# Attention: q beside k in one fp32 transpose, operands put together by on-chip transfers, products over causal columns only

### What is the reference?

```python
# 32 heads: q, k, v are [4, 8, 576, 64], f is [4, 8, 576]
scores = (q @ k^T) / 8
cum = cumsum(log(clip(f, 1e-4, 1)))
scores = where(causal, -1e9, scores + cum[:, None] - cum[None, :])
attn = softmax(scores)                       # rows of 576
x = (attn @ v)  ->  [2304, 512]
x = (sigmoid(x @ w_gate) * (x @ w_val)) @ w_out      # d_ff 1536
out = elu(x @ w2_in) @ w2_out                        # d_ff 2048
```

### What does the change do?

The raw q and k of a head now lie side by side in SBUF, 64 columns each, and one fp32 transpose of a 128-column block turns both. ScalarE writes the high part of the transposed block from PSUM, and VectorE the low part. Two on-chip transfers put q's high and low parts one above the other in a third slot, and after these have landed two more put k's parts into the freed rows. `qkt` has four buffers in place of two, operands are made two heads ahead, and the first score product and the value products lose the columns that the causal mask makes zero.

```diff
-        qkt = carve(2 * 3 * S).rearrange("p (r a s) -> p r a s", r=2, a=3)
+        qkt = carve(4 * 3 * S).rearrange("p (r a s) -> p r a s", r=4, a=3)
         v2 = carve(4 * QT * P).rearrange("p (r t n) -> p r t n", r=4, t=QT)
 
-        q2 = acts[:, 0:2 * QT * P].rearrange("p (r t n) -> p r t n", r=2, t=QT)
-        k2 = carve(2 * QT * 3 * D).rearrange("p (r t n) -> p r t n", r=2, t=QT)
+        raw_qk = raw[:, 0:8 * QT * D].rearrange("p (r h t a d) -> p r h t a d", r=2, h=2, t=QT, a=2)
+        raw_v = raw[:, 8 * QT * D:].rearrange("p (r h t d) -> p r h t d", r=2, h=2, t=QT)
 ...
+            def q_side(h, r):
+
+                sp.wait_ge(s_qkhi, 2 * h + 2)
+                sp.wait_ge(s_qklo, 2 * h + 2)
+                for a in range(2):
+                    sp.dma_start(qkt[a * D:(a + 1) * D, r, 2, :].bitcast(F32), qkt[0:D, r, a, :].bitcast(F32)
+                                 ).then_inc(s_qside, 16)
+
+            def k_side(h, r):
+
+                sp.wait_ge(s_qside, 32 * h + 32)
+                for a in range(2):
+                    sp.dma_start(qkt[0:D, r, a, :].bitcast(F32), qkt[D:P, r, 1 - a, :].bitcast(F32)
+                                 ).then_inc(s_kside[r % 2], 16)
 
 ...
+            for h in range(2):
+                q_side(h, h)
+                k_side(h, h)
 ...
             def step(s, c, i):
+                if within(s, 0, NH - 3):
+                    q_side(s + 2, (c + 2) % 4)
                 if within(s, 0, NH - 3):
                     sp.wait_ge(s_max, 5 * s + 5)
                     load_decay(s + 2, c % 2)
+                    k_side(s + 2, (c + 2) % 4)
 ...
-            def cut_qk(h, n, c):
-
-                slot, hh = c // 2 % 2, c % 2
-
-                loads, turned = at_hand(pool, 96 * (n // 2) + (32, 96)[slot]), at_hand(pool, 4 * h - 4)
-                pool.wait_ge(s_const, 4)
-                if isinstance(h, int) and h == 0:
-                    pool.wait_ge(s_first, 64)
-                else:
-                    pool.wait_ge(s_raw[slot], loads)
-                if within(h, 2, NH):
-                    pool.wait_ge(s_qt, turned)
-                hi(q2[:, hh, :, 0:D], raw[:, slot, 0, hh]).then_inc(s_qkhi, 1)
-                hi(k2[:, hh, :, 0:D], raw[:, slot, 1, hh]).then_inc(s_qkhi, 1)
-                hi(k2[:, hh, :, 2 * D:3 * D], raw[:, slot, 1, hh]).then_inc(s_qkhi, 1)
 ...
-            def qt_copy(h, r, m):
-
-                act.wait_ge(s_qt, 4 * h + m + 1)
-                if m < 3:
-                    nc.scalar.copy(qkt[:, r, m, 0:FULL * P], q_bank(m)).then_inc(s_qta, 1)
-                else:
-                    nc.scalar.copy(qkt[:, r, :, FULL * P:S],
-                                   q_bank(m)[:, 0:3 * REST].rearrange("p (a n) -> p a n", a=3)
-                                   ).then_inc(s_qta, 1)
+            def qk_hi(h, r, m):
+
+                act.wait_ge(s_qt, 2 * h + m + 1)
+                cols = (slice(0, FULL * P), slice(FULL * P, S))[m]
+                nc.scalar.copy(qkt[:, r, 0, cols], q_bank(m)[:, 0:(FULL * P, REST)[m]]).then_inc(s_qkhi, 1)
 ...
-            def cut(h, c, a):
-
-                slot, hh = c // 2 % 2, c % 2
-                x = (q2, k2)[a][:, hh]
-                dve.wait_ge(s_qkhi, 3 * h + (1, 3)[a])
-                cut_lo(x[:, :, D:2 * D], raw[:, slot, a, hh], x[:, :, 0:D]).then_inc((s_qlo, s_klo)[a], 1)
-
-            def qt_copies(h, r):
-
-                dve.wait_ge(s_qt, 4 * h + 3)
-                nc.vector.tensor_copy(qkt[:, r, 2, 0:FULL * P], q_bank(2)).then_inc(s_qtd, 1)
+            def qk_lo(h, r, m):
+
+                dve.wait_ge(s_qkhi, 2 * h + m + 1)
+                cols = (slice(0, FULL * P), slice(FULL * P, S))[m]
+                cut_lo(qkt[:, r, 1, cols], q_bank(m)[:, 0:(FULL * P, REST)[m]], qkt[:, r, 0, cols]
+                       ).then_inc(s_qklo, 1)
 ...
-            def qk_turn(h, r, m, wait):
-
-                dst = q_bank(m).bitcast(F32R)
-                src = [q2[:, r], k2[:, r, :, 0:P], k2[:, r, :, D:D + P]]
+            def qk_turn(h, n, c, m, wait):
+
+                dst, slot, hh = q_bank(m), c // 2 % 2, c % 2
                 if m == 0:
-                    pe.wait_ge(s_qlo, h + 1)
-                if m == (1 if isinstance(h, int) and h == 0 else 0):
-                    pe.wait_ge(s_klo, h + 1)
+                    loads = at_hand(pe, 96 * (n // 2) + (32, 96)[slot])
+                    if isinstance(h, int) and h == 0:
+                        pe.wait_ge(s_first, 64)
+                    else:
+                        pe.wait_ge(s_raw[slot], loads)
                 if wait is not None:
-                    n = at_hand(pe, wait[1])
-                    if m == 3:
-                        pe.wait_ge(s_cast, 3)
-                    pe.wait_ge(wait[0], n)
-                if m < 3:
+                    free = at_hand(pe, wait[1])
+                    pe.wait_ge(s_cast, 3)
+                    pe.wait_ge(wait[0], free)
+                if m == 0:
                     for t in range(FULL):
-                        last = nc.tensor.transpose(dst[:, t * P:(t + 1) * P], src[m][:, t], ident_r[:, :])
+                        last = nc.tensor.transpose(dst[:, t * P:(t + 1) * P],
+                                                   raw_qk[:, slot, hh, t].rearrange("p a d -> p (a d)"),
+                                                   ident[:, :])
                 else:
-                    for a in range(3):
-                        last = nc.tensor.transpose(dst[:, a * REST:(a + 1) * REST],
-                                                   src[a][0:REST, FULL], ident_r[0:REST, 0:REST])
+                    last = nc.tensor.transpose(dst[:, 0:REST],
+                                               raw_qk[0:REST, slot, hh, FULL].rearrange("p a d -> p (a d)"),
+                                               ident[0:REST, 0:REST])
                 last.then_inc(s_qt, 1)
 
-            def scores(s, r, t):
+            def scores(s, c, t):
+                r = c % 4
                 if t == 0:
-                    pe.wait_ge(s_qta, 3 * s + 3)
-                    pe.wait_ge(s_qtd, s + 1)
+                    done = at_hand(pe, 32 * ((s - c % 2) // 2) + 32)
+                    pe.wait_ge(s_cast, 3)
+                    pe.wait_ge(s_kside[c % 2], done)
                 if t < 2:
                     if within(s, 1, NH):
                         pe.wait_ge(s_max, 5 * s - 1 + t)
                 elif t >= 3:
                     pe.wait_ge(s_max, 5 * s + (1, 3)[t - 3])
                 rows = ROWS[t]
-                qs = qkt[:, r, 0, t * P:t * P + rows]
+                qs = qkt[:, r, 2, t * P:t * P + rows]
                 if t < FULL:
-                    n = max(WIDTH[t], 256)
+                    n = WIDTH[t]
                     o = ps[:, S_BANK + t % 3, 0:n]
                     nc.tensor.matmul(o, qs, qkt[:, r, 1, 0:n], start=True, stop=False)
-                    nc.tensor.matmul(o, qs, qkt[:, r, 2, 0:n], start=False, stop=False)
+                    nc.tensor.matmul(o, qs, qkt[:, r, 0, 0:n], start=False, stop=False)
                     last = nc.tensor.matmul(o[:, t * P:(t + 1) * P], ident_b[:, :], mask_b[:, :],
                                             start=False, stop=True)
                 else:
@@ -1025,7 +1019,7 @@
                         o = ps[0:REST, S_BANK + 1 + a, 0:HALF]
                         cols = slice(a * HALF, (a + 1) * HALF)
                         nc.tensor.matmul(o, qs, qkt[:, r, 1, cols], start=True, stop=False)
-                        nc.tensor.matmul(o, qs, qkt[:, r, 2, cols], start=False, stop=a == 0)
+                        nc.tensor.matmul(o, qs, qkt[:, r, 0, cols], start=False, stop=a == 0)
                     last = nc.tensor.matmul(o[:, HALF - REST:HALF], ident_b[0:REST, 0:REST],
                                             mask_b[0:REST, 0:REST], start=False, stop=True)
                 last.then_inc(s_score, 1)
@@ -1056,57 +1050,60 @@
                     pe.wait_ge(s_o, 2 * h - 1 + g)
                 pe.wait_ge(s_ptlo, 5 * h + (2, 5)[g])
                 for b in range(keys):
+                    q0 = max(0, b * P - g * QA)
                     for a in range(2):
-                        last = nc.tensor.matmul(ps[:, O_BANK + g, 0:cols], v2[:, c % 4, b, :],
-                                                parts[a][:, b, :], start=b == 0 and a == 0,
+                        last = nc.tensor.matmul(ps[:, O_BANK + g, q0:cols], v2[:, c % 4, b, :],
+                                                parts[a][:, b, q0:cols], start=b == 0 and a == 0,
 ...
+                feeds = within(s, 0, NH - 3)
                 older = within(s, 2, NH + 1)
                 done = 5 * s - 5
 
                 def score(t):
                     if within(s, 0, NH - 1):
-                        scores(s, c % 2, t)
+                        scores(s, c, t)
 
                 def operand(m):
-                    if more:
-
```

(93 more changed lines are left out.)

17 lines of the change are left out of this document (3 added, 14 removed).

### What does the profiler show before the change?

One profiled execution on the slowest core, in us unless ns is written; L12 is line 12 of the kernel. 1 busy time (PEld: TensorE's weight loads), 2 busy tenths in 40 slices (PEclk: granted clock), 3 DMA queues, 4 the chain that ended last, 5 costly groups with the idle time before them and its releaser, 6 DMA issues.

```text
span 1115.9 us, 18776 instructions
## 1 busy us (share of the span) xinstructions
PE 1099.6 (99%) x6560; PEld 1029.4 (92%) x6560; DVE 541.4 (49%) x1312; ACT 428.3 (38%) x1087; POOL 215.9 (19%) x361
## 2 busy tenths in 40 slices
PE   6999999999999999999999999999999999999998
PEld 5888888889999999999999999999999999999997
DVE  7888888896852212122122256553433334343333
ACT  5999999983212212112122121232323223232222
POOL 6677777784001001001010000000000000000000
PEclk9999999999999999999999999999999999999999
DMA  6455555566432002020020034300101010010000
GB/s 157 123 142 135 130 138 136 140 178 188 127 95 85 1 10 76 1 87 1 1 85 1 1 113 132 115 19 1 57 1 57 1 41 16 0 56 0 29 1 29
DMA packets 107741, 75.46 MB, mean 68 GB/s; under 512 B 60768, under 2 KB 93536, under 8 KB 107680
## 3 DMA queue, kind: packets, MB, share of 16 engines
q1 hardware_dynamic: 107680, 74.62, 23.6%
HBM read 55.65 MB, written 18.95 MB: 67 GB/s over the span
## 4 chain that ended last, share of the span: by engine, by line
PE 97%; DVE 1%; SPq 1%; issue 1%; ACT 0%; DMA 0%; POOL 0%; DVEq 0%
PE ps L1133 20%; PE ps L1135 19%; PE ps L1134 19%; PE ps L1205 18%; PE ps L1060 6%; PE ps L1044 5%; PE ps L998 3%; PE ps L1019 2%; PE ps L1020 2%; PE ps L1001 1%; PE ps L1021 1%; PE ps L1027 1%; PE ps L1028 1%; SPq L326 0%; PE ps L1029 0%
## 5 line engine op out<-in xcount | busy, mean ns | idle before, releaser
L1205 PE MATMUL ps<-weights,hid 128*128 128x512 f32 x864 | 213.5, 391 | 0.7 <-DVE hid L767 0.7
L1205 PEld LDWEIGHTS ps<-weights,hid 128*128 128x128 f32 x864 | 160.7, 188 | 28.9 <-DVE hid L767 1.1
L1133 PE MATMUL ps<-acts_odd,weights 128*128 128x384 f32 x480 | 161.6, 337 | 0.8 <-issue 0.8
L1134 PE MATMUL ps<-acts_odd,weights 128*128 128x384 f32 x480 | 161.5, 336 | 0.0
L1133 PE MATMUL ps<-acts,weights 128*128 128x384 f32 x480 | 161.0, 335 | 0.4 <-DVE acts L767 0.4
L1135 PE MATMUL ps<-acts_odd,weights 128*128 128x384 f32 x480 | 161.4, 336 | 0.0
L1135 PE MATMUL ps<-acts,weights 128*128 128x384 f32 x480 | 161.0, 335 | 0.0
L1134 PE MATMUL ps<-acts,weights 128*128 128x384 f32 x480 | 160.7, 335 | 0.0
L916 DVE TENSOR_TENSOR probs<-ps,probs 128x384 f32<-128x384 f32 x72 | 40.1, 557 | 245.4 <-PE ps L1135 245.4
L767 DVE TENSOR_TENSOR hid<-probs,hid 128x384 fp32r<-128x384 f32 x168 | 94.1, 560 | 97.5 <-ACT hid L727 55.7
L933 DVE TENSOR_SCALAR probs<-probs 128x384 f32<-128x384 f32 x96 | 34.5, 360 | 179.6 <-ACT probs L725 179.6
(11 more groups left out here) (88 smaller groups left out, 1864.7 us busy)
## 6 DMA issues: line engine op xcount, KB each, us to landing
late<-cum_scratch SPq DMA_DIRECT2D x32, 288.0 KB, 3.4
x_scratch<-late SPq DMA_DIRECT2D x64, 144.0 KB, 2.4
stage<-in_moe_w_out_dram SPq DMA_DIRECT2D x28, 256.0 KB, 3.4
xraw<-x_scratch SPq DMA_DIRECT2D x6, 768.0 KB, 5.4
y_scratch<-probs SPq DMA_DIRECT2D x6, 768.0 KB, 4.2
xraw<-y_scratch SPq DMA_DIRECT2D x6, 768.0 KB, 5.5
raw<-in_q_dram SPq DMA_DIRECT2D x32, 128.0 KB, 2.4
raw<-in_k_dram SPq DMA_DIRECT2D x32, 128.0 KB, 2.5
```

What stands on the lines that cost most here:

```text
L1133: nc.tensor.matmul(o, w(0), x(0), start=start, stop=False)
L1134: nc.tensor.matmul(o, w(0), x(1), start=False, stop=False)
L1205: last = nc.tensor.matmul(o, hid[:, r, a, m * P:(m + 1) * P], weights[:, at:at + DM], start=u == 0 and a + w_lo == 0, stop=u == U2 - 1 and ...
```

### How fast was the old version?

| What | Value |
| --- | --- |
| Median of 3 runs (lowest, highest) | 1117.82 us (1116.06, 1198.64) |
| Span of the profiled execution | 1115.9 us |
| TensorE busy in the span | 1099.6 us, 99% |
| VectorE, ScalarE, GpSimd busy in the span | 541.4, 428.3, 215.9 us |
| In 100 to 140 us (attention): TensorE, VectorE, ScalarE, GpSimd busy | 40.00, 34.47, 36.84, 28.85 us |
| The same stretch: mean share of the DMA engines, granted clock | 0.55, 1.00 |
| Store of half a head's output, 144 KB, median from issue to landing | 2.4 us |
| Decay rows of a head, 288 KB, median from issue to landing | 3.4 us |

### Faster or slower?

New time over old: 1.0508, so slower.

The changed kernel took 1174.44 us (median of 4 runs, 1173.41 to 1176.59), against 1118.2 us before. The ratio is 1.0508, with a 95% interval from 1.0493 to 1.0524: 5% slower. One of the four runs of the kernel before, 1198.64 us, fell in a slower state of the chip and is left out of the ratio. The profiled execution has a span of 1171.5 us, against 1115.9 us.

What follows compares the result with a forecast made beforehand. The DMA-issuing engine was to become the bound at 8.2 us a step: 1118 us before, plus 20 for about 30 steps, plus 10 at the start, gives 1148; predicted 1147 us, range 1112 to 1172.

Steps and rivals of the forecast that it cites:

- What TensorE loses: Attention stage: shorter transposes save some 0.9 us a head, narrower products 0 to 0.4; TensorE alone comes to about 6.5 us.
- What the transfers add to a step: Issuing engine, each head: 2.4 us of issues plus 1 to 1.3 of waiting; step 8.2 us, 0.65 more, 20 us in all.
- The start: First score product, now at 10.27 us, waits for two issues and two landings until 21 us: another 10 us.
- The other side: Attention stage: issues and landings overlap better than counted, the step follows TensorE at about 6.6 us: 1099 us.
- TensorE's gaps: Attention stage: new gaps on TensorE may also lower its granted clock; no size given.

### Why was the prediction wrong?

The direction and the cause were forecast: the engine that issues the DMAs becomes the bound, and the kernel gets slower. The size was not. The forecast was 1147 us with a range up to 1172, and 1174.44 us was measured, 56 us more than before where 29 were expected.

The main cause of the measured outcome is the four on-chip transfers a head, issued in order by one engine that must wait, between two and two, until the first have landed. With the transfers left out, and everything else of the change kept, the kernel took 1097.2 us. They cost 77 us, and the rest of the change gains 21. In the changed kernel this engine waits for nothing from 60 to 220 us but that landing (19.1 us in 17 recorded waits), and the chain of waits from 100 to 125 us runs over its issues and landings with no computing engine in it.

**What TensorE loses: held, somewhat too large.** The prediction put its step at about 6.5 us by shorter transposes and narrower products. Without the transfers the step was 6.72 us. The five fp32 transposes took 0.74 us, not 0.5. The narrow products alone, put into the kernel before, took it to 1111.08 us, 0.26 us a head, inside the 0 to 0.4 us given.

**What the transfers add to a step: the term that was mis-sized.** The prediction set 3.4 to 3.7 us of issues and waiting against 2.2 to 2.8 us that the issuing engine had to spare. It put the growth at 0.65 us a step, 20 us in all. Its own bounds allow 0.6 to 1.5 us, and it took nearly the lowest, without a reason; the highest would have given a time above its range. Measured were 1.47 us a step (9.10 against 7.63), 46 us in all. The parts can be read off the engine's list, from the first q transfer of one head to that of the head two later (100.76 to 118.85 us). Counted from the first of a pair to the next issue, the four transfers take 2.8 us a head, where 2.4 was expected. The pauses for the landing take 1.2 us, as expected (1 to 1.3). The rest of the list, which the kernel before has too, takes 5.0 us, which leaves 2.5 us of its step of 7.57 to spare. So 4.0 us were added to a gap of 2.5 us, and that makes the 1.5. The experiments agree on both halves of what was added: with the wait left out the kernel took 1142.73 us, and with the same bytes in two issues in place of four 1148.7 us (both compute wrong scores).

**The start: the size held, but it was no idle time.** The first score product moved from 10.3 to 21.3 us, where 21 us was forecast. These 11 us and the 46 of the steps are the 57 us by which the stage grew, so adding them was right. But they are the first transfers' part of the same list, and reordering it did not save them: with the first transfers issued ahead of the second pair's loads, that product ran at 14.4 us, and the kernel still took 1174.45 us.

**The other side: did not occur.** Issues and landings do not overlap better than counted, and the step did not follow TensorE. It did so only where the stores and the landing wait were both taken off the issuing engine: there the middle of the stage ran at 6.86 us a head. TensorE's gaps did lower its granted clock, to 0.87 in 60 to 220 us. That did not set the step, because the chain of waits from 100 to 125 us does not pass through TensorE, and from 60 to 220 us hardly does (at most 1.5% for any of its lines).

**What the prediction left out.** Versions that unload the issuing engine ran into other waits. ScalarE stands still for 1.2 us when it issues the two output stores itself, and that version took 1148.62 us. GpSimd issues as quickly, but when it issues the four transfers its wait for the landing holds up the scaling of the probabilities: 1211.14 us. With the k transfers moved behind the loads to hide the landing, they come behind a store that needs this step's own output, while the next first score product waits for the k transfers: a ring, and 1187.72 us. With one transfer fewer and that store moved to GpSimd the kernel took 1125.65 us. Last, the landing wait was left out, the output stores went to GpSimd, and all four transfers with all their bytes stayed. That kernel, whose scores are wrong, took 1118.16 us. In the middle of the stage its head took 6.86 us and its chain of waits was TensorE's, although the DMA engines' share was 1.04 by the profile's count and a transfer landed 3.9 us after its issue (2.4 in the changed kernel). So the bytes and the DMA engines are not what made a step of 9.1 us. The Trainium skill, on its page "DMA: Bandwidth & Descriptors" in the section "Issuing engines are not separate DMA queues", says that issuing from several engines saves only the time on the sequencer, since all run on the same 16 DMA engines. These traces agree that this time can be saved, and show that here it was the bound: with the same bytes, the kernel without the landing wait went from 1142.73 to 1118.16 us when GpSimd issued the stores. Landings get longer as the DMA engines fill, but no run shows a step that the DMA engines themselves bound.

What stays open: every version with the transfers and the whole computation took 1124 us or more, with 7.2 us a head or more in the middle of the stage. How that splits between later landings and the order of the list was not separated. Nor was it tested why the first four heads and the last two cost 15 us more than without transfers in the kernel whose middle runs at TensorE's pace.

### What carries over to other kernels?

Before an on-chip transfer takes over an engine's work, sum up the list of the engine that issues it, with the slot from one issue to the next and not the duration of the row, and do so for its old list too. What the step leaves beside the old list is the room. Here the slots gave 2.5 us of it, where the recorded waits had said 2.2 and the durations 2.8. Where such bounds leave 0.6 to 1.5 us open, forecast from their middle or say why not. A transfer that overwrites what another one reads puts a whole landing (2.4 us here) into the list; what hides it must not itself wait for this step's results. Two parts of a change should be timed apart: here the narrower products gain 7 us by themselves and were lost in a change that costs 56. And read a stage's middle apart from its ends: an average of 7.26 us a head hid a step of 6.86.

### What did the runs show of the hardware?

fp32r products under 256 columns took less time than the wider ones in their place. Ten value products, six of 320 columns, two of 192 and two of 64, took 1.32 us (133.49 to 134.81 in the kernel without transfers, clock 1.00); ten of 320 had taken 1.55 (136.31 to 137.86 in the kernel before). That is 15% less time for 24% fewer columns. An fp32 transpose of a 128 x 128 block took 0.135 us (four in 0.54, from start to next start) and the fp32r one 0.087 (twelve in 1.04): 1.6 times the time for fp32.

Issuing a DMA cost the same on three engines: two issues took 1.11 to 1.17 us on SP, 1.16 us on ScalarE and 1.03 to 1.09 us on GpSimd, and ScalarE began nothing else from 124.75 to 126.04 us in the kernel that shows it. One issue of 288 KB over 128 partitions (0.51 us) cost no more than one of 144 KB. A merged transfer thus saves its slot, though its landing came later (3.2 us in the median against 2.4).
